# The last step of a fused attention, MLP, MLP kernel: product order, gate order, short last block and split last output

## What was changed

In the last step, TensorE issues products 2 and 7 ahead of the older gate G22 (and so of G22, G21, G12 of the step before), and the last step's own gates are used in the order G11, G21, G22, G12; VectorE and ScalarE make them in a matching order. In the last unit of each MLP, products 5 and 3 (on T1 and B22) and the uses of G22 and G12 take only the columns of real tokens, 494 instead of 502. The last block's output is copied and stored in two halves, the first as soon as its bank is complete and stored by SyncE, the second stored by ScalarE.

```diff
+        TAIL = TB - (NBLK * TB - NTOK)
...
+        def second_block(s):
+
+            return TAIL if s // PAIRS % UPP == UPP - 1 else TB
...
             store_y(UNITS - 1, 0)
-            store_y(UNITS - 1, 1)
-
-            for n in range(2):
-                sp.wait_ge(y_out[n], 16 * UNITS)
+            sp.wait_ge(last_copied[0], 1)
+            sp.dma_start(out[NBLK - 1][:, 0, :], y_sb[:, 1, 0, :]).then_inc(y_out[1], 16)
+
+            sp.wait_ge(y_out[0], 16 * UNITS)
+
+            sp.wait_ge(y_out[1], 16 * (UNITS - 1 + 2))
...
             def product(s, bank, a, b, first):
                 uu, p = divmod(s, PAIRS)
-                return three_passes(ps[:, bank, 0:TB], w7_hi[:, p, a, :], w7_lo[:, p, a, :],
-                                    x_hi[uu % 2][:, b, 0:TB], x_lo[uu % 2][:, b, 0:TB], first, True)
+
+                cols = slice(0, second_block(s) if b in (T1, B22) else TB)
+                return three_passes(ps[:, bank, cols], w7_hi[:, p, a, :], w7_lo[:, p, a, :],
+                                    x_hi[uu % 2][:, b, cols], x_lo[uu % 2][:, b, cols], first, True)
...
+                toks = slice(0, second_block(s) if n == 1 else TB)
                 for m in range(CT):
                     cols = slice(m * P, (m + 1) * P)
-                    last = three_passes(ps[:, Y + 2 * n + m, 0:TB], wo_hi[:, p, f, cols], wo_lo[:, p, f, cols],
-                                        g_hi[i][:, :], g_lo[i][:, :], opens,
+                    last = three_passes(ps[:, Y + 2 * n + m, toks], wo_hi[:, p, f, cols], wo_lo[:, p, f, cols],
+                                        g_hi[i][:, toks], g_lo[i][:, toks], opens,
                                         i in (G21, G12) and p == PAIRS - 1)
+                    if m == 0 and i == G12 and s == NS - 1:
+                        last.then_inc(last_half_done, 1)
                 last.then_inc(g_used[i], 1)
 
-            for s in range(NS + 1):
-                if s < NS:
-                    products_1(s)
+            for s in range(NS):
+                products_1(s)
                 if s >= 1:
                     use(s - 1, G11)
-                    use(s - 1, G22)
-                if s < NS:
-                    products_2(s)
+
+                    if s < NS - 1:
+                        use(s - 1, G22)
+                products_2(s)
                 if s >= 1:
+                    if s == NS - 1:
+                        use(s - 1, G22)
                     use(s - 1, G21)
                     use(s - 1, G12)
                 if s == 0:
                     fold(1, 2)
                     fold(1, 3)
-                if s < NS:
-                    products_3(s)
+                products_3(s)
+
+            for i in (G11, G21, G22, G12):
+                use(NS - 1, i)
...
+            act.wait_ge(last_half_done, 1)
+            act.wait_ge(y_out[1], 16 * (UNITS - 1))
+            nc.scalar.activation(y_sb[:, 1, 0, :], ps[:, Y + 2, 0:TB], ACT.Copy).then_inc(last_copied[0], 1)
+            act.wait_ge(g_used[G12], NS)
+            nc.scalar.activation(y_sb[:, 1, 1, :], ps[:, Y + 3, 0:TB], ACT.Copy).then_inc(last_copied[1], 1)
+            act.wait_ge(last_copied[1], 1)
+            act.dma_start(out[NBLK - 1][:, 1, :], y_sb[:, 1, 1, :]).then_inc(y_out[1], 16)
...
                 if s >= 1:
-                    low_part(s - 1, G21)
+                    if s < NS:
+                        low_part(s - 1, G21)
                     if not first_mlp(s - 1):
                         dve.wait_ge(h12_ready, s)
                     gate(s - 1, G12, h12[:, :])
+                    if s == NS:
+                        low_part(s - 1, G22)
...
+                    if s == NS - 1:
+                        dve.wait_ge(h21_ready, s + 1)
+                        gate(s, G21, h21[:, :])
                     if not first_mlp(s):
                         dve.wait_ge(h22_ready, s + 1)
                     gate(s, G22, h22[:, :])
```

More of the change, by code:

```diff
@@ L216, in attention_mlp_mlp @@
         y_out = [sem(f"y_out{i}") for i in range(2)]
+        last_half_done = sem("last_half_done")
+        last_copied = [sem(f"last_copied{i}") for i in range(2)]
+        TAIL = TB - (NBLK * TB - NTOK)
+        assert 0 < TAIL <= TB and TAIL % 2 == 0
         def first_mlp(s):
             return s < HALF
+        def second_block(s):
+            return TAIL if s // PAIRS % UPP == UPP - 1 else TB
         def x_source(c):
@@ L811, in _ @@
                         relu(s - 1, G12, h12[:, :])
-                    high(s - 1, G21)
+                    if s < NS:
+                        high(s - 1, G21)
                 if s < NS:
@@ L846, in _ @@
                         copy_z(z12, 2, 1)
+                    if s == NS - 1:
+                        high(s, G21)
                     high(s, G22)
-                if p == 0 and uu >= 1:
+                if p == 0 and 1 <= uu < UNITS:
                     copy_y(uu - 1, 1)
+            act.wait_ge(last_half_done, 1)
[5 more added lines that the diff above has]
+            act.dma_start(out[NBLK - 1][:, 1, :], y_sb[:, 1, 1, :]).then_inc(y_out[1], 16)
         @block.vector
@@ L1019, in _ @@
                     nc.vector.tensor_tensor(h12[:, :], ps[:, BC, 0:TB], u2[:, :], ALU.add).then_inc(h12_ready, 1)
[L1020 to L1023, removed]
+                    if s < NS:
+                        if not first_mlp(s - 1):
+                            dve.wait_ge(h21_ready, s)
+                        gate(s - 1, G21, h21[:, :])
+                        low_part(s - 1, G22)
                 if s < NS:
```

## What the kernel has to compute

```python
def _attn_ref(q, k, v, tau):
    qn = q / (np.linalg.norm(q, axis=1, keepdims=True) + 1e-06)
    kn = k / (np.linalg.norm(k, axis=1, keepdims=True) + 1e-06)
    s = kn.transpose(0, 2, 1) @ qn / tau
    s = s - s.max(-1, keepdims=True)
    a = np.exp(s)
    a /= a.sum(-1, keepdims=True) + 1e-09
    return (v @ a).astype(np.float32)
...
def _moe_ref(x, w_in, w_out):
    h = x @ w_in
    relu6 = np.clip(h + 3.0, 0.0, 6.0)
    return ((h * relu6 / 6.0) @ w_out).astype(np.float32)
...
def _moe2_ref(x, w_in, w_out):
    h = x @ w_in
    r = np.maximum(h, 0.0)
    return ((r * r) @ w_out).astype(np.float32)
...
    return _moe2_ref(x=_moe_ref(x=x, **moe_kwargs), **moe2_kwargs)
```

## The kernel as it stood

| what | value |
|---|---|
| time, median of 3 runs | 1047.2 us (1046.67 to 1047.28) |
| the profiled execution: its own time, its span | 1047.09 us, 1045.3 us |
| TensorE matmuls busy | 1038.2 us, 99% of the span |
| VectorE busy | 895.6 us, 86% |
| ScalarE busy | 545.4 us, 52% |
| chain that ended last, TensorE's share | 94% |
| mean busy time of one matmul of 502 columns | 389 ns |

### One profiled run, no edit

One profiled execution on the slowest core, in us unless ns is written; L12 is line 12 of the kernel. 1 busy time (PEld: TensorE's weight loads), 2 busy tenths in 40 slices (PEclk: granted clock), 3 DMA queues, 4 the chain that ended last, 5 costly groups with the idle time before them and its releaser, 6 DMA issues.

```text
span 1045.3 us, 12531 instructions
## 1 busy us (share of the span) xinstructions
PE 1038.2 (99%) x4586; PEld 860.6 (82%) x4586; DVE 895.6 (86%) x1476; ACT 545.4 (52%) x930; POOL 45.5 (4%) x65
## 2 busy tenths in 40 slices
PE   9999999999999999999999999999999999999998
PEld 8888888888888888888888888888888888888886
DVE  5899989889889989888888888889888888888785
ACT  7776656566565656656554434434344434434333
POOL 3411000000000000000000000000000000000000
PEclk9999999999999999999999999999999999999999
DMA  9701021131131220224442010001002002000000
GB/s 365 277 30 31 11 99 46 61 124 42 65 114 41 77 88 36 96 75 155 142 171 95 1 40 40 1 30 50 1 1 79 1 1 80 1 1 37 3 1 40
DMA packets 31022, 69.27 MB, mean 66 GB/s; under 512 B 3056, under 2 KB 11504, under 8 KB 30960
## 3 DMA queue, kind: packets, MB, share of 16 engines
q1 hardware_dynamic: 30240, 66.89, 17.9%
q10 hardware_dynamic: 720, 1.57, 0.4%
HBM read 44.58 MB, written 23.87 MB: 65 GB/s over the span
## 4 chain that ended last, share of the span: by engine, by line
PE 94%; DMA 2%; DVE 1%; SPq 1%; ACT 1%; issue 1%; DVEq 0%
PE ps L528 31%; PE ps L529 31%; PE ps L530 31%; DMA k_sb<-in_k 2%; SPq L341 1%; SPq L343 0%; PE ps L497 0%; DVE ps L879 0%; ACT sq L687 0%; DVE s_f L946 0%; ACT w_hi L741 0%; PE ps L550 0%; DVE w_lo L935 0%; PE ps L541 0%; PE ps L545 0%
## 5 line engine op out<-in xcount | busy, mean ns | idle before, releaser
L786 ACT ACTIVATE g_hi<-u 128x502 fp32r<-128x502 f32 x384 | 239.5, 624 | 314.7 <-DVE u L992 174.9
L528 PE MATMUL ps<-g_hi,wo_hi 128*128 128x502 f32 x768 | 298.8, 389 | 0.7 <-DVE g_lo L861 0.7
L529 PE MATMUL ps<-g_lo,wo_hi 128*128 128x502 f32 x768 | 298.6, 389 | 0.0
L530 PE MATMUL ps<-g_hi,wo_lo 128*128 128x502 f32 x768 | 298.5, 389 | 0.0
L861 DVE TENSOR_TENSOR g_lo<-u,g_hi 128x502 fp32r<-128x502 f32 x384 | 260.0, 677 | 12.7 <-ACT g_hi L786 7.6
L528 PE MATMUL ps<-x_hi,w_hi 128*128 128x502 f32 x672 | 261.4, 389 | 0.3 <-DVE w_lo L935 0.3
L530 PE MATMUL ps<-x_hi,w_lo 128*128 128x502 f32 x672 | 261.2, 389 | 0.0
L529 PE MATMUL ps<-x_lo,w_hi 128*128 128x502 f32 x672 | 261.2, 389 | 0.0
L528 PEld LDWEIGHTS ps<-g_hi,wo_hi 128*128 128x128 f32 x768 | 144.3, 188 | 31.2 <-DVE g_lo L861 1.5
L530 PEld LDWEIGHTS ps<-g_hi,wo_lo 128*128 128x128 f32 x768 | 144.3, 188 | 29.8
L529 PEld LDWEIGHTS ps<-g_lo,wo_hi 128*128 128x128 f32 x768 | 144.3, 188 | 29.7
(11 more groups left out here) (97 smaller groups left out, 699.5 us busy)
## 6 DMA issues: line engine op xcount, KB each, us to landing
x_raw<-in_v SPq DMA_DIRECT2D x12, 502.0 KB, 5.0
y_dram<-y_sb SPq DMA_DIRECT2D x12, 502.0 KB, 2.8
x_raw<-y_dram SPq DMA_DIRECT2D x12, 502.0 KB, 4.0
out_y<-y_sb SPq DMA_DIRECT2D x12, 502.0 KB, 2.7
wo_raw<-in_w_out SPq DMA_DIRECT2D x16, 256.0 KB, 2.7
q_sb<-in_q SPq DMA_DIRECT2D x7, 512.0 KB, 13.7
w_dram<-w_hi SPq DMA_DIRECT2D x8, 448.0 KB, 3.6
w_dram<-w_lo SPq DMA_DIRECT2D x8, 448.0 KB, 4.4
```

Of the source, the lines that this page charges most:

```text
L528: nc.tensor.matmul(dst, w_hi, m_hi, start=first, stop=False, skip_group_check=True)
L529: nc.tensor.matmul(dst, w_hi, m_lo, start=False, stop=False, skip_group_check=True)
L530: return nc.tensor.matmul(dst, w_lo, m_hi, start=False, stop=final, skip_group_check=True)
L786: nc.scalar.activation(g_hi[i][:, :], u[:, i, 0:TB], ACT.Copy).then_inc(g_hi_ready[i], 1)
```

## Forecast, written ahead of the run

The prediction took TensorE to bound the kernel where the change acts, and summed 1.0 (columns) + 1.0 (gaps) + 0.4 (copy) + 0.5 (store) = 2.9 us, from 1047.2 to 1044.3 us, 8 times in 10 within 1043.5 to 1045.2.

## Measured

The edit hardly moved the run time (-0.24%).

The changed kernel takes 1044.74 us (median of 13 runs, 1044.45 to 1044.86) against 1047.19 us (13 runs): the ratio is 0.9976, 95% interval 0.9969 to 0.9984, or 2.45 us less. The prediction was 1044.3 us. The span of the profiled execution fell by 2.4 us as well, from 1045.3 to 1042.9 us, so the two traces can account for nearly all of it.

The account below looks back on a forecast made before the run.

Parts of the forecast that it names:

- The gaps: Last step on TensorE: seventh product 1.36 us earlier and G21 before G22 remove 1.0 us of waiting for gates.
- The copy: After the last matmul: the copy covers 502 elements per partition rather than 1004, 0.59 us for 1.01, 0.4 us less.
- The store: From the last copy's end to the span's end: half a block lands 0.5 us sooner, if the rest is fixed latency.
- strongest slower case: ScalarE's store starts over a microsecond later than SyncE's, narrower matmuls save nothing, the gap only moves to G21: 1047.6 us.
- The columns: Short last block: 288 matmuls over 494 columns instead of 502 save 3.6 ns each, 1.0 us in all.
- a little less: Allowance on the narrower matmuls' 1.0 us: the saving shrinks slightly if a part of a matmul is fixed.

## Review

### Why the prediction was right, and where a term was off

The forecast was 1044.3 us, 2.9 us less, as the sum of four terms: 1.0 us for narrower products, 1.0 us of TensorE gaps, 0.4 us of copy, 0.5 us of store. Measured were 1044.74 us, 2.45 us less, inside the range of 1043.5 to 1045.2 us. By the two traces the terms came to 0.21, 1.12, 0.42 and 0.72 us, less 0.07 us by which the traced execution of the changed kernel happened to be later at the second step: 2.4 us of span. That the forecast came so near is in part luck: two of its terms were taken smaller than its own working gives. The gaps are 16.93 us less 15.8, which is 1.1 and not 1.0; half of a store's 1.35 us is 0.68 and not 0.5. With these the sum would have been 3.2 us, or 1044.0 us.

**The main cause** is that the end of the kernel lost its stalls and part of its tail together: 1.12 us of TensorE waiting for gates, and 1.14 us between the start of the last matmul and the end. Both hang on the new order of the last gates. With the gates in the old order and everything else kept, the kernel took 1046.57 us, 0.9996 of before (0.9987 to 1.0005).

**The gaps (forecast 1.0 us, measured 1.12).** The prediction named both moves, products 2 and 7 ahead by six matmuls and G21 before G22, and gave their effect as one number. Neither does it alone. With the products early but the old gate order, VectorE idled 1.05 us in front of h12, which needs product 3, and G22's low part sat behind it in VectorE's program; TensorE's stretch from product 1 to the last matmul was 16.28 us, against 15.39 with both moves and 16.51 with neither. With the new gate order but the products in their old place it was 16.61 us, in two gaps. The early products start VectorE's chain sooner: its first `u` begins 5.58 us after product 1 of the last step (at 1029.58) where it was 6.95 us (at 1031.09). The new order of gates lets VectorE fill this time with G21 while product 3 is still to come.

**The copy (forecast 0.4, measured 0.42)** was as read from the rows, 0.59 us for 1.01. With one copy and one store, and all else of the change kept, the kernel took 1045.70 us. The shorter copy needs the same condition as the store below: with the halves alone the last copy ended 0.4 us sooner after the last matmul too (1.03 us after its start, for 1.43), and the kernel gained next to nothing.

**The store (forecast 0.5, measured 0.72)** was right in kind, but a condition was missing from its reasoning, that the DMA engines are free when the last half is issued. With the halves alone added to the kernel before, the time was 1046.85 us, 0.9998 of before (interval 0.9989 to 1.0007). In that run the first block's 502 KB were issued at 1040.54 us, the halves had to follow them, and landed after 2.9 and 3.0 us. In the changed kernel G21 is used second, so the first block's store starts 1.3 us sooner relative to the last matmul; its data are gone before the halves' begin, and these land after 2.0 and 2.1 us. From the last matmul's start to the end of the span: 4.65 us with neither, 4.56 with the halves alone, 4.53 with the gate order but one store, 3.51 with both. That the last half goes out from ScalarE's queue cost next to nothing (no run sends it from SyncE's), and the microsecond more for its start that the strongest slower case assumed did not appear (2.1 us to landing against 2.0 for SyncE's half). The Trainium skill says in "DMA: Bandwidth & Descriptors", section "Issuing engines are not separate DMA queues", that DMAs started by different engines run on the same 16 DMA engines and interleave; the trace agrees, with 3.0 us to landing on either queue when the first block's data were under way.

**The columns (forecast 1.0, measured 0.21) are the term that was mis-sized.** The failing step was the division of 0.226 us by 502 to get 3.6 ns for eight columns. From product 1 of the second step to product 1 of the last, the changed kernel took 958.58 us for 958.79 before, 0.8 ns for each of the 258 narrowed matmuls in it. With all products back at full width, and all else of the change kept, the same stretch was 958.79 us again and the kernel took 1044.95 us, 0.9981 of before against 0.9976. The prediction allowed for such a shortfall as "a little less", and as one part of its strongest slower case, that the narrower matmuls save nothing. Yet over a wider range the slope is real: in the run with a narrower width in each step of the last unit the distance fell to 0.217 us at 480 columns, 0.203 at 448 and 0.189 at 416, near proportion. So the first eight columns below 502 gave less than a third of their share. Why that is stays open; no run isolates it. Waits for gates are not the reason: the trace has no idle time before the matmuls of the narrowed units. The Trainium skill's "TensorE: Matmul & The Clock Gate", section "Back-to-back issue gap", gives columns / 2.4 + 2.5 ns for an isolated matmul at the full clock. Worked out from that, as an estimate, 502 and 494 columns would take 211.7 and 208.3 ns, 3.3 ns apart, or 0.96 us for 288 matmuls. The same section gives about 131 ns at 512 columns for a stream of weight loads and matmuls, which is what this kernel is. The traces have 226.7 and 225.7 ns, 1.0 apart, so neither figure holds for these matmuls and the measurement decides.

In sum 0.8 us of the forecast was missing from the columns, and 0.1 us of gaps and 0.2 us of store came on top.

### What to carry to other kernels

At the end of a kernel, two changes can be worth next to nothing alone and their full price together: ask of each which other wait would end last next, an in-order engine's earlier instruction (h12 before the low part) or data of an earlier store. Splitting the last store pays only if the store before it is out of the DMA engines' way, so let the other outputs finish early. And do not price a change of 2% in a matmul's width by proportion; look at the distance between starts at both widths, or count it as nothing until measured. When an effect of 0.2 us is read from two traces, compare a stretch that starts behind the part whose length varies from one execution to the next.

### What the runs showed of the hardware that was not expected

- Matmuls of this kind (128x128 weights, 4-byte operands, granted clock 1.0): 226.7 ns apart at 502 columns, 225.7 at 494, 217 at 480, 212 at 464, 203 at 448, 189 at 416, 175 at 384. The step from 502 to 494 gives about 1 ns, the one from 494 to 480 8 to 9 ns.
- From product 1 of the second step to product 1 of the last, TensorE took the same time in every trace with the same widths: 958.79 us with all products 502 columns wide (three traces), 958.58 us with the short last block (four). Ahead of that stretch the same work took between 65.09 and 65.84 us.
- A store of 251 KB landed in 2.0 to 2.1 us with the DMA engines free, one of 502 KB in 2.6 to 2.8 us; the same 251 KB took 2.9 to 3.0 us when 502 KB had been issued 0.5 to 1.0 us ahead of it, whichever of the two engines issued it.
